# First weight of the feed-forward in slabs of two row blocks by 512 columns, two split in the attention and six in the first chunk

**Trace summary.** One profiled execution on the slowest core, in us unless ns is written; L12 is line 12 of the kernel. 1 busy time (PEld: TensorE's weight loads), 2 busy tenths in 40 slices (PEclk: granted clock), 3 DMA queues, 4 the chain that ended last, 5 costly groups with the idle time before them and its releaser, 6 DMA issues.

```text
span 810.4 us, 13725 instructions
## 1 busy us (share of the span) xinstructions
PE 775.2 (96%) x5500; PEld 603.0 (74%) x5500; DVE 418.4 (52%) x751; ACT 307.9 (38%) x668; POOL 225.7 (28%) x130
## 2 busy tenths in 40 slices
PE   8998889888999999999999999999999999999996
PEld 4565656555666678888888888888888888889995
DVE  4776888888787743314634023733035622038216
ACT  3776677677777633213211114102122111132222
POOL 4997788788882000000000000000000010000003
PEclk8999999999999999999999999999999999999999
DMA  8687687666775342406002160002440020400710
GB/s 217 145 216 186 163 190 210 173 181 165 176 189 152 93 132 92 156 27 182 0 1 104 39 195 27 1 0 104 158 102 1 1 105 26 156 1 1 302 61 27
DMA packets 69711, 90.33 MB, mean 111 GB/s; under 512 B 24080, under 2 KB 52624, under 8 KB 66832
## 3 DMA queue, kind: packets, MB, share of 16 engines
q1 hardware_dynamic: 69216, 88.86, 38.3%
q10 hardware_dynamic: 432, 0.59, 0.2%
HBM read 62.53 MB, written 13.63 MB: 94 GB/s over the span
## 4 chain that ended last, share of the span: by engine, by line
PE 81%; DVE 10%; DMA 3%; ACT 3%; issue 2%; SPq 1%; POOL 0%; ACTq 0%; DVEq 0%; POOLq 0%
PE ps_y L890 8%; PE ps_y L891 8%; PE ps_y L889 8%; PE ps_h L890 8%; PE ps_h L889 8%; PE ps_h L891 8%; PE ps_out L816 6%; PE ps_scores L758 5%; PE ps_ring L889 4%; PE ps_ring L890 4%; PE ps_ring L891 4%; DVE neg_max L1154 3%; DVE w_lo L1190 2%; PE ps_turn L785 2%; DMA spare<-in_w_ch 2%
## 5 line engine op out<-in xcount | busy, mean ns | idle before, releaser
L1239 DVE SCALAR_TENSOR_TENSOR h_lo<-ps_h,h_hi 128x512 fp32r<-128x512 f32 (+1 forms) x80 | 51.0, 638 | 306.5 <-ACT h_hi L1050 306.5
L1050 ACT ACTIVATE h_hi<-ps_h 128x512 fp32r<-128x512 f32 (+1 forms) x80 | 44.5, 556 | 316.0 <-PE ps_h L891 315.8
L997 ACT ACTIVATE probs<-ps_scores,neg_max 128x576 f32<-128x576 f32 (+1 forms) x160 | 118.4, 741 | 68.2 <-DVE neg_max L1154 67.0
L1154 DVE TENSOR_REDUCE neg_max<-ps_scores 128x1 f32<-128x576 f32 (+1 forms) x160 | 119.5, 749 | 46.6 <-PE ps_scores L760 38.5
L889 PE MATMUL ps_h<-normed_hi,w_hi 128*128 128x512 f32 (+1 forms) x320 | 119.7, 374 | 0.0
L890 PE MATMUL ps_h<-normed_lo,w_hi 128*128 128x512 f32 (+1 forms) x320 | 119.2, 373 | 0.0
L891 PE MATMUL ps_h<-normed_hi,w_lo 128*128 128x512 f32 (+1 forms) x320 | 119.2, 373 | 0.0
L889 PE MATMUL ps_y<-h_hi,w_hi 128*128 128x512 f32 (+1 forms) x320 | 118.9, 371 | 0.0
L891 PE MATMUL ps_y<-h_hi,w_lo 128*128 128x512 f32 (+1 forms) x320 | 118.4, 370 | 0.0
L890 PE MATMUL ps_y<-h_lo,w_hi 128*128 128x512 f32 (+1 forms) x320 | 118.3, 370 | 0.0
L680 POOL TENSOR_TENSOR rstd<-moments,eps 128x1 f32<-128x1 f32 x18 | 4.3, 240 | 402.7 <-DVE moments L1203 401.6
(11 more groups left out here) (145 smaller groups left out, 1369.4 us busy)
## 6 DMA issues: line engine op xcount, KB each, us to landing
moved<-parts SPq DMA_DIRECT2D x28, 432.0 KB, 5.7
raw<-in_qk SPq DMA_DIRECT2D x15, 576.0 KB, 6.5
swapped<-in_qk SPq DMA_DIRECT2D x60, 144.0 KB, 5.4
spare<-in_w_ch SPq DMA_DIRECT2D x13, 512.0 KB, 4.3
v_main<-in_v SPq DMA_DIRECT2D x32, 128.0 KB, 2.4
x_scratch<-tokens SPq DMA_DIRECT2D x16, 256.0 KB, 2.3
wx_hi<-wo_hi_scratch SPq DMA_DIRECT2D x4, 1024.0 KB, 4.7
wx_lo<-wo_lo_scratch SPq DMA_DIRECT2D x4, 1024.0 KB, 7.6
```

The lines of the kernel that those rows point to most:

```text
L997: act.activation(p[0:rows, h, :].rearrange("p (c n) -> p c n", c=2), ps_scores[h][0:rows, :, 0:NC], ACT.Exp, bias=neg_max[0:rows, par, t, ...
L1050: act.activation(h_hi[:, f % 2, 0:CHS[c]], ps_h[f % 2][:, 0:CHS[c]], ACT.Relu).then_inc(h_hi_ready, 1)
L1154: dve.tensor_reduce(neg_max[0:rows, pair % 2, t, h:h + 1], ps_scores[h][0:rows, :, 0:NC], AX.XY, ALU.max, negate=True).then_inc(max_ready, 1)
L1239: dve.scalar_tensor_tensor(out=h_lo[:, f % 2, 0:CHS[c]], in0=ps_h[f % 2][:, 0:CHS[c]], scalar=0.0, in1=h_hi[:, f % 2, 0:CHS[c]].bitcast(F3 ...
```

**Old kernel.**

- median of 3 runs: 810.37 us (807.07 to 811.32)
- the profiled execution: 812.25 us, its span 810.4 us
- TensorE matmul (PE) busy: 775.2 us, 96%
- VectorE (DVE) busy: 418.4 us, 52%
- ScalarE (ACT) busy: 307.9 us, 38%
- GpSimd (POOL) busy: 225.7 us, 28%
- mean granted TensorE clock: 0.992 of full speed

**Task.**

```python
q_rot, k_rot = rotate(q), rotate(k)
scores = np.matmul(q_rot, k_rot.transpose(0, 1, 3, 2)) / np.sqrt(64)
attn = softmax(scores)
x = heads_to_features(np.matmul(attn, v))            # 4 x 576 x 512
mu, var = x.mean(-1), x.var(-1)
xn = (x - mu) / np.sqrt(var + 1e-6) * g_ln
x = x + np.maximum(xn @ w_ch1, 0.0) @ w_ch2          # w_ch1 512 x 2048, w_ch2 2048 x 512
gate = sigmoid(causal_conv(x, conv_w))               # 5 taps
out = (gate * (x @ w_val)) @ w_out                   # both 512 x 512
```

**Modification.** A slab of the first weight becomes two row blocks of 512 columns in place of one row block of 1024 columns, so that two slabs hold all rows for four of the sixteen hidden blocks. Two slabs are split in the attention, in pairs 4 and 6 (each half with a ScalarE and a VectorE instruction of its own, the VectorE halves at the end of pairs 4, 5, 6 and 7), and their loads are issued two pairs ahead. The other six join the list of slabs of the first chunk, between those of the second weight; the product that needs them waits for the slab's place in that list. The list has 18 entries in place of 12, so the output weight comes later in it. The core of the diff:

```diff
-SLABS = (FT + 2 * KT) * DM // SLAB
-FIRST_SLABS = KT * FF // SLAB
+UP_COLS = 512
+UP_STEP = SLAB // UP_COLS
+UP_TILES = UP_COLS // P
+UP_SLABS = KT // UP_STEP
+FIRST_SLABS = UP_SLABS
+FIRST_LATE = [("down", 0), ("up", 2), ("down", 1), ("up", 3), ("up", 4), ("down", 2), ("up", 5), ("down", 3), ("up", 6),
+              ("down", 4), ("up", 7), ("down", 5), ("down", 6), ("down", 7), ("out", 0), ("out", 1), ("value", 0), ("value", 1)]
+SLABS = len(FIRST_LATE)
-FIRST_SLAB = 3
+SLAB_PAIRS = (4, 6)
...
-    if FIRST_SLAB <= pair < FIRST_SLAB + FIRST_SLABS:
-        steps = after(steps, ("turn", LOW, 0), ("slab", pair - FIRST_SLAB, 0))
+    if pair in SLAB_PAIRS:
+        steps = after(steps, ("turn", LOW, 0), ("slab", SLAB_PAIRS.index(pair), 0))
...
-    if FIRST_SLAB <= pair < FIRST_SLAB + FIRST_SLABS:
-        steps = after(steps, ("scores", 1, 4), ("slab", pair - FIRST_SLAB, 0))
-    if FIRST_SLAB < pair <= FIRST_SLAB + FIRST_SLABS:
-        steps = after(steps, ("scores", 1, 1), ("slab", pair - FIRST_SLAB - 1, 1))
+    if pair in SLAB_PAIRS:
+        steps = after(steps, ("scores", 1, 4), ("slab", SLAB_PAIRS.index(pair), 0))
+    if pair - 1 in SLAB_PAIRS:
+        steps = after(steps, ("scores", 1, 4), ("slab", SLAB_PAIRS.index(pair - 1), 1))
...
-W2_SLABS = FT * DM // SLAB
-OUT_SLABS = W2_SLABS + KT * DM // SLAB
-SLAB_AFTER = {n - 1: n for n in range(1, OUT_SLABS)} | {FT - 3: OUT_SLABS, FT - 2: OUT_SLABS + 1}
+W2_SLABS = FIRST_LATE.index(("out", 0))
+OUT_SLABS = FIRST_LATE.index(("value", 0))
+SLABS_AFTER = ((1, 2), (3,), (4, 5), (6,), (7,), (8,), (9,), (10,), (11,), (12,), (13,), (14,), (15,), (16,), (17,))
-    if kind == "up" and n in SLAB_AFTER:
-        FIRST_CHUNK.append(("slab", SLAB_AFTER[n]))
+    if kind == "up" and n < len(SLABS_AFTER):
+        FIRST_CHUNK += [("slab", m) for m in SLABS_AFTER[n]]
...
-        first_slabs = [(a[:, 0, n:n + SLAB], hi[:, 0, n:n + SLAB], lo[:, 0, n:n + SLAB], k)
-                       for k, (a, hi, lo) in enumerate(slabs(w_ch1, w1, 1)) for n in range(0, FF, SLAB)]
-        first_places = [spare[:, 2 * S:2 * S + SLAB], x_tok[:, :, :].rearrange("p a n -> p (a n)"), spare[:, 0:SLAB]]
-        late_slabs = [slab for dram, halves in ((w_ch2, w2), (w_out, wx), (w_val, wx))
-                      for slab in slabs(dram, halves, SLAB // DM)]
+        def up_slab(n):
+            k, col = n % UP_SLABS * UP_STEP, n // UP_SLABS * UP_COLS
+            part = (slice(None), slice(k, k + UP_STEP), slice(col, col + UP_COLS))
+            return w_ch1.rearrange("(t p) n -> p t n", p=P)[part], w1[0][part], w1[1][part], k
+
+        first_slabs = [up_slab(n) for n in range(FIRST_SLABS)]
+        first_places = [spare[:, 2 * S:2 * S + SLAB], x_tok[:, :, :].rearrange("p a n -> p (a n)")]
+        whole = {"down": slabs(w_ch2, w2, SLAB // DM), "out": slabs(w_out, wx, SLAB // DM), "value": slabs(w_val, wx, SLAB // DM)}
+        late_slabs = [up_slab(n) if name == "up" else whole[name][n] + (None,) for name, n in FIRST_LATE]
...
-                at_least(sp, slab_lo, HALVES * (n - 2))
-                if n in (1, 2):
-
-                    sp.wait_ge(scores_ready, 2 * UNITS)
-                sp.dma_start(first_places[n % 3], first_slabs[n][0]).then_inc(slab_landed[n % 3], 16)
+                weight, hi, _, _ = first_slabs[n]
+
+                sp.wait_ge(scores_ready, 2 * UNITS)
+                sp.dma_start(like(first_places[n], hi), weight).then_inc(slab_landed[n], 16)
...
-                weight, hi, _ = late_slabs[n]
+                weight, hi, _, _ = late_slabs[n]
...
-                if FIRST_SLAB - 1 <= pair < FIRST_SLAB - 1 + FIRST_SLABS:
-                    land_first(pair - FIRST_SLAB + 1)
+                if pair + 2 in SLAB_PAIRS:
+                    land_first(SLAB_PAIRS.index(pair + 2))
...
-            for n in range(4, OUT_SLABS + 2):
+            for n in range(4, SLABS):
-                if n == OUT_SLABS + 1:
+                if n == SLABS - 1:
...
-                    if c == 0:
-                        pe.wait_ge(slab_lo, HALVES * FIRST_SLABS)
+                if c == 0 and f == 0:
+                    pe.wait_ge(slab_lo, HALVES * FIRST_SLABS)
+                elif c == 0 and f % UP_TILES == 0:
+                    last_slab = ("up", (f // UP_TILES + 1) * UP_SLABS - 1)
+                    pe.wait_ge(late_lo, FIRST_LATE.index(last_slab) + 1)
...
-                    pe.wait_ge(late_lo, f // (SLAB // DM) + 1)
+                    pe.wait_ge(late_lo, FIRST_LATE.index(("down", f // (SLAB // DM))) + 1)
...
-                act.wait_ge(slab_landed[n % 3], 16 * (n // 3 + 1))
-                act.activation(hi, first_places[n % 3], ACT.Copy, scale=g_tile[:, k:k + 1]).then_inc(slab_hi, 1)
+                act.wait_ge(slab_landed[n], 16)
+                for j in range(UP_STEP):
+                    act.activation(hi[:, j, :], like(first_places[n], hi)[:, j, :], ACT.Copy,
+                                   scale=g_tile[:, k + j:k + j + 1]).then_inc(slab_hi, 1)
...
-                _, hi, _ = late_slabs[n]
-                act.copy(hi, like(late_places[n % 3], hi)).then_inc(late_hi, 1)
+                _, hi, _, k = late_slabs[n]
+                place = like(late_places[n % 3], hi)
+                if k is None:
+                    act.copy(hi, place).then_inc(late_hi, UP_STEP)
+                else:
+                    for j in range(UP_STEP):
+                        act.activation(hi[:, j, :], place[:, j, :], ACT.Copy, scale=g_tile[:, k + j:k + j + 1]).then_inc(late_hi, 1)
...
-                if half == 0:
-                    dve.wait_ge(slab_hi, n + 1)
-                cols = slice(half * SLAB // HALVES, (half + 1) * SLAB // HALVES)
-                dve.scalar_tensor_tensor(out=lo[:, cols], in0=first_places[n % 3][:, cols], scalar=g_tile[:, k:k + 1],
-                                         in1=hi[:, cols].bitcast(F32), op0=ALU.mult, op1=ALU.subtract).then_inc(slab_lo, 1)
+                dve.wait_ge(slab_hi, HALVES * n + half + 1)
+                dve.scalar_tensor_tensor(out=lo[:, half, :], in0=like(first_places[n], hi)[:, half, :],
+                                         scalar=g_tile[:, k + half:k + half + 1], in1=hi[:, half, :].bitcast(F32),
+                                         op0=ALU.mult, op1=ALU.subtract).then_inc(slab_lo, 1)
...
-                dve.wait_ge(late_hi, n + 1)
-                _, hi, lo = late_slabs[n]
-                dve.tensor_tensor(lo, like(late_places[n % 3], hi), hi.bitcast(F32), ALU.subtract).then_inc(late_lo, 1)
+                dve.wait_ge(late_hi, UP_STEP * (n + 1))
+                _, hi, lo, k = late_slabs[n]
+                place = like(late_places[n % 3], hi)
+                if k is None:
+                    dve.tensor_tensor(lo, place, hi.bitcast(F32), ALU.subtract).then_inc(late_lo, 1)
+                    return
+                for j in range(UP_STEP):
+                    split = dve.scalar_tensor_tensor(out=lo[:, j, :], in0=place[:, j, :], scalar=g_tile[:, k + j:k + j + 1],
+                                                     in1=hi[:, j, :].bitcast(F32), op0=ALU.mult, op1=ALU.subtract)
+                split.then_inc(late_lo, 1)
```

**Estimate beforehand.** The prediction took VectorE and ScalarE to bound the attention and TensorE the first chunk. An attention gain of 14 to 18 us, with 0 to 1 us of new waits, took 810.4 to about 795.5 us (790.5 to 801.5).

**Outcome.** The kernel now needs 1.6% less time.

The changed kernel takes 797.74 us in the median (796.90 to 799.13), the kernel before 810.85 us: a ratio of 0.984 with a 95% interval of 0.981 to 0.987, or about 13 us. The two profiled executions differ by 14.6 us of span (810.4 to 795.8).

The account below looks back on a forecast made before the run.

Parts of the forecast that it names:

- What sets the pace of the attention: In the attention, VectorE and ScalarE were said to set the pace of the pairs, with TensorE not full.
- The pace of a pair without a slab: In the attention, a pair without a slab was taken at 14.96 us, against 16.97 us with one.
- The gain in the attention: In the attention, 21.8 us of excess over nine pairs, less the cost of two remaining slabs: 14 to 18 us gained.
- The price of the two slabs that stay: In the attention, four half splits behind a pair's last maximum were priced at 1 to 2 us each, 4 to 8 together.
- The sum: For the whole kernel, 810.4 us minus about 15 was to give 795.4 us.
- Waits for landing would go: In the attention, ScalarE's waits for late slabs, up to 2.1 us at once, should go with loads two pairs ahead.
- The chunk: In the first feed-forward chunk, the six moved slabs were to fit beside a busy TensorE, with 0 to 1 us new waits.
- The place called the tightest: In the first chunk, the output weight's later save was named the tightest spot, within 0 to 1 us of new waits.
- The rival: In the first chunk, six slabs hold ScalarE and stall TensorE, 28 us together, about 823 us; slower by over 0.5%: 0.03.

**Why the prediction was right.**

The forecast was 795.5 us (790.5 to 801.5) and faster; 797.7 were measured. The main cause is that split work is paid for in the attention and free in the first feed-forward chunk. In the attention it stands in VectorE's order ahead of the maxima that TensorE, through ScalarE, waits for: with a slab in each pair TensorE was busy for 20.4 of 23 us. In the chunk TensorE is busy for all of 88 us whether the slabs are there or not. Nine pairs of the attention fell from 156.46 to 142.15 us, and the chunk, with six slabs more, went from 92.23 to 92.22. With two of the six slabs put back into the attention the kernel took 808.0 us, and the pairs with a half split (VectorE's part of half a slab) 16.5 to 18.0 us in place of 14.97.

- **What sets the pace of the attention.** The forecast said VectorE and ScalarE, of pairs in general. That holds only for pairs with split work. Without it TensorE was busy for 22.8 of 23 us, VectorE for 18.1 and ScalarE for 17.4, so TensorE itself is the limit there, and taking more work off VectorE can't bring a pair below 14.97 us.
- **The pace of a pair without a slab**, 14.96 us by rows of late pairs that had none, and assumed to hold for the early pairs too: it did, at 14.97 to 14.99 us.
- **The gain in the attention**, 14 to 18 us: 15.7 us at the first relu of the chunk. That includes 1.35 us that the forecast didn't have, of a pair in which TensorE no longer waited for an operand that a transfer moves. No split work needs to go for that: the same pair fell by 1.26 us in the old kernel with all its slabs loaded one pair earlier.
- **The price of the two slabs that stay**, 4 to 8 us: 7.4 us, near the upper bound. The sum had the four half splits on VectorE at 1 to 2 us each; they cost 1.54 each, 6.2 together. The two ScalarE parts, which had no term of their own, cost 0.6 us each. The forecast read 2.51 us as the time that a half occupies VectorE and didn't ask how much of it is waiting. Most of it is: with the halves moved to where GpSimd is idle they took 0.74 us, a new slab cost 2.0 us in place of 3.7, and the kernel took 793.7 us. Both halves of a new slab were held up by GpSimd at a pair's end, and only one of an old slab, which fits the old one's 2.0 us.
- **Waits for landing would go**: they did, but alone they were worth nothing that the times show. The old kernel with its slabs loaded one pair earlier took 813.7 us against 812.2. In its profile pairs 3 to 5 were 5.4 us shorter and pairs 6 and 7 4.7 us longer; there TensorE's granted clock fell to 0.65 and 0.59 after it had been busy for 2.7 of 4 us. The forecast didn't see that the 19.37 us of one early pair held such a fall (0.59), and that falls come after split work also where nothing waits for a landing.
- **The chunk**, 0 to 1 us of new waits: none reached TensorE. The place called the tightest, the later save of the output weight, did hold ScalarE for 3.39 us, and 0.51 us of slack were left behind it.
- **What the sum left out**: 1.1 us came back behind the first relu, 0.75 of them behind the last one (24.2 us before, 25.0 after). The old kernel with earlier loads took 24.9 us there and the changed kernel with its halves moved 24.2, so it doesn't go with the slabs; its cause is open. That these 1.1 us and the 1.35 us above nearly cancel is luck.

The rival, that each of the six slabs would hold ScalarE and stall TensorE in the chunk, to 823 us, needed halves of 2.51 us and landing waits of 2.1 us there. The halves took 0.75 us, with GpSimd busy for only 3.3 of 88 us, and the one wait for a load was 0.30 us.

**What to carry to other kernels.**

Move side work, such as preparing operands, from a stage where the limiting engine waits for the engine that does it to one where it doesn't, and read both stages by windows rather than by the shares of the whole run. Before pricing a piece of work by its duration in a row, look for the same operation elsewhere in the trace: a threefold difference (0.75 and 2.51 us here) suggests that the row holds a wait, and that another place in the same pair may do better. A wait that is plain in the trace, as that for the landing, can be worth nothing by itself.

**What the hardware showed.**

The half split is a VectorE instruction with two inputs in SBUF. At a pair's end, where it starts inside a GpSimd instruction, it ended about half a microsecond after that one: 2.51 us for work of 0.75. In the kernel before, the other half began just ahead of a GpSimd instruction, and there GpSimd was the longer one, 3.10 us against 2.65 in a pair without a split (timelines of VectorE and of GpSimd):

```profile
119.06 0.77 DVE L1190 SCALAR_TENSOR_TENSOR w_lo<-spare,g_ln,w_hi 128x512 fp32r<-128x512 f32 x1
...
119.22 3.10 POOL L658 TENSOR_TENSOR swapped<-swapped,sin 128x1152 f32<-128x1152 f32 x1
```

The Trainium skill, SBUF — State Buffer, section "Who interferes with whom", says that "A DVE instruction with two SBUF inputs contends with a GpSimd instruction that reads SBUF" and that the one that comes second is blocked until the first has finished. The trace agrees in both orders, with the 2.51 us of VectorE and the 3.10 of GpSimd. It differs in one point: at a pair's end the GpSimd instruction that came first was longer too, 3.15 us against 2.63 in pairs without a split.

TensorE's granted clock fell in some pairs in which it had been busy for 2.7 of 4 us and not in others with the same numbers. Three pairs with such a fall took 19.3 to 19.4 us in place of 16.95, a fourth 18.0 in place of 16.5. Less idle time in the attention may thus also be what narrowed the spread of the runs (807 to 817 us for the kernel before over 19 runs, 796.9 to 799.1 for the changed one over 4), but that wasn't tested.
